# Low parts of one token mix moved from GpSimd to VectorE, and one row shift moved ahead of a weight split

### Which function is being tuned?

```python
# attention: scores only within a hash bucket of 6 bits; (B, H, S, D) = (2, 8, 768, 64)
mask = q_bucket[:, :, :, None] == k_bucket[:, :, None, :]
scores = np.where(mask, scale * np.matmul(q, k.transpose(0, 1, 3, 2)), -1e9)
attn = np.exp(scores - np.max(scores, axis=-1, keepdims=True))
x = np.matmul(attn / (attn.sum(-1, keepdims=True) + 1e-09), v)     # then heads side by side: (B, S, 512)
# token mix and gated MLP
x_prev = np.concatenate([np.zeros((B, 1, D)), x[:, :-1, :]], axis=1)
xk = mu_k * x + (1.0 - mu_k) * x_prev
xr = mu_r * x + (1.0 - mu_r) * x_prev
k = np.maximum(xk @ w_k, 0.0)
x = (k * k @ w_v) / (1.0 + np.exp(-(xr @ w_r)))
# sequence mixer and MLP
u = x + (x.transpose(0, 2, 1) @ U @ V).transpose(0, 2, 1)
out = u + np.maximum(u @ w_ch1, 0.0) @ w_ch2
```

### What does the change do?

VectorE takes over the four low parts of block 0's mix, one after each of four steps of the last rounds; GpSimd no longer has them, and waits for two of them before it writes an `xf` buffer again. `mix_block_0(3)` stands behind `denominator(p, 2)`, and `shift_low(p, 0)` ahead of `split_b_weights`. ScalarE's copy of the last mixed part goes from step -11 to step -8 of round 8.

```diff
-        MIX_STEPS = {(PAIRS - 1, 2): 0, (PAIRS - 1, 4): 1, (PAIRS - 1, 9): 2, (PAIRS, -11): 3}
+        MIX_LOW_STEPS = {(PAIRS - 1, 5): 0, (PAIRS - 1, 11): 1, (PAIRS, -10): 2, (PAIRS, -4): 3}
+        MIX_STEPS = {(PAIRS - 1, 2): 0, (PAIRS - 1, 4): 1, (PAIRS - 1, 9): 2, (PAIRS, -8): 3}
...
-            def low_of_block_0(d):
-                pool.wait_ge(mixed_hi, d + 1)
-                sub(xkl[:, d, :], xf[:, d % 2, :], xkh[:, d, :]).then_inc(mixed_lo, 1)
-
             def step(p, first=False, last=False):
...
                 if last:
-                    low_of_block_0(0)
                     mix_block_0(2)
                 split_v(p, 1, n + 1, first)
                 widen(p, 0)
-                if last:
-                    low_of_block_0(1)
-                    mix_block_0(3)
                 denominator(p, 2)
                 if last:
-                    low_of_block_0(2)
-                    low_of_block_0(3)
+                    mix_block_0(3)
+                    pool.wait_ge(mixed, DT)
+                    shift_low(p, 0)
                 split_b_weights(p, n + 2)
                 pool.wait_ge(w_split, p + 1)
-                shift_low(p, 0)
+                if not last:
+                    shift_low(p, 0)
                 widen(p, 1)
                 denominator(p, 3)
...
@@ VectorE, round_
                     if kt == 3:
                         inverse(p, u)
+                    if last and (p, m) in MIX_LOW_STEPS:
+                        mix_low(0, 1, MIX_LOW_STEPS[p, m])
```

### What does the profiler show before the change?

The page is one execution under the profiler, slowest core; times in us unless marked ns, Lnnn a source line. Parts: engine busy times, 40 slices in busy tenths (PEclk is TensorE's granted clock), DMA queues, the critical chain, the costliest instruction groups (busy, mean ns, idle before and its releaser), DMA issues.

```text
span 748.6 us, 12513 instructions
## 1 busy us (share of the span) xinstructions
PE 717.5 (96%) x3932; PEld 642.6 (86%) x3932; DVE 388.0 (52%) x739; ACT 326.2 (44%) x688; POOL 189.7 (25%) x232
## 2 busy tenths in 40 slices
PE   7679999999999997999999999999999999999998
PEld 7568888888888987988898888888998998988987
DVE  3577989999898984455564654322311131113112
ACT  1466788797888893333333444332111111111110
POOL 2071545255462794000000054435000000000000
PEclk9898999999999998999999999999999999999999
DMA  5876685666855600000001023212110020001001
GB/s 120 181 189 142 142 201 122 158 161 140 200 125 131 157 1 1 1 0 6 1 0 61 0 85 118 85 48 65 71 57 0 1 84 0 0 0 43 1 1 42
DMA packets 60143, 55.05 MB, mean 74 GB/s; under 512 B 34000, under 2 KB 48848, under 8 KB 59088
## 3 DMA queue, kind: packets, MB, share of 16 engines
q1 hardware_dynamic: 60112, 54.65, 29.1%
HBM read 23.57 MB, written 3.15 MB: 36 GB/s over the span
## 4 chain that ended last, share of the span: by engine, by line
PE 82%; DVE 4%; SPq 4%; POOL 3%; DMA 3%; issue 2%; ACT 2%; DVEq 0%; ACTq 0%; POOLq 0%
PE psum L650 74%; PE psum L666 6%; SPq L344 2%; DMA chunks<-chunks 2%; DVE row_min L1190 1%; DVE chunks L1149 1%; PE psum L744 1%; POOL chunks L481 1%; PE psum L841 1%; DMA chunks<-gx 1%; ACT o_main L967 1%; DVE xT L1211 1%; PE psum L714 1%; ACT chunks L975 1%; DVE chunks L1157 1%
## 5 line engine op out<-in xcount | busy, mean ns | idle before, releaser
L650 PE MATMUL psum<-chunks 128*128 128x512 f32 (+2 forms) x1200 | 257.1, 362 | 8.1 <-DMA chunks<-gx 6.5
L650 PEld LDWEIGHTS psum<-chunks 128*128 128x128 f32 x1200 | 213.6, 191 | 33.6 <-DMA chunks<-gx 4.3
L650 PE MATMUL psum<-uTh,chunks 128*128 128x384 f32 x512 | 141.6, 339 | 0.0
L1149 DVE TENSOR_TENSOR chunks<-psum,chunks 128x384 fp32r<-128x384 f32 x240 | 128.7, 549 | 22.4 <-ACT chunks L967 20.5
L1386 DVE SCALAR_TENSOR_TENSOR al<-psum,ah 128x384 fp32r<-128x384 f32 x64 | 35.7, 558 | 201.2 <-ACT ah L1127 201.2
L1127 ACT ACTIVATE ah<-psum 128x384 fp32r<-128x384 f32 x64 | 31.5, 492 | 221.7 <-PE psum L650 221.7
L650 PE MATMUL psum<-chunks,ah 128*128 128x512 f32 x384 | 121.9, 399 | 0.0
L650 PE MATMUL psum<-chunks,v_split 128*128 128x384 f32 x384 | 113.1, 378 | 5.7 <-ACT o_main L967 3.9
L481 POOL TENSOR_TENSOR chunks<-raw,chunks 128x512 f32 (+4 forms) x48 | 67.7, 1438 | 185.7 <-ACT chunks L967 184.4
L666 PE MATMUL psum<-ident,x 128*128 128x128 f32 x672 | 109.1, 276 | 5.5 <-DVE chunks L1149 2.4
L967 ACT CAST chunks<-psum 128x384 fp32r<-128x384 f32 x192 | 91.9, 483 | 41.5 <-PE psum L666 25.7
(11 more groups left out here) (81 smaller groups left out, 570.2 us busy)
## 6 DMA issues: line engine op xcount, KB each, us to landing
chunks<-chunks SPq DMA_DIRECT2D x16, 576.0 KB, 5.1
raw<-in_moe_w_ch_dram SPq DMA_DIRECT2D x32, 256.0 KB, 2.8
chunks<-chunks SPq DMA_DIRECT2D x16, 384.0 KB, 6.1
x<-in_q_dram SPq DMA_DIRECT2D x16, 192.0 KB, 2.9
x<-in_k_dram SPq DMA_DIRECT2D x16, 192.0 KB, 3.6
vn<-in_v_dram SPq DMA_DIRECT2D x16, 192.0 KB, 3.7
chunks<-chunks SPq DMA_DIRECT2D x16, 192.0 KB, 6.3
chunks<-in_bucket SPq DMA_DIRECT2D x16, 192.0 KB, 5.0
```

The costliest lines, as they stand in the source:

```text
L650: return nc.tensor.matmul(dst, a, b, start=start, stop=stop)
L1149: return nc.vector.tensor_tensor(dst, x, hi.bitcast(F32), ALU.subtract)
```

### How long did it take before?

| what | value |
|---|---|
| time, median of 3 runs | 750.05 us (749.12 to 750.05) |
| time of the profiled execution | 750.74 us |
| its span | 748.6 us |
| PE busy in the span | 717.5 us (96%) |
| share of the chain that ended last | PE 82%, DVE 4%, POOL 3% |
| 270 to 282 us: busy PE, DVE, ACT, POOL | 10.99, 10.23, 10.41, 11.62 of 12 us |
| 282 to 296 us: busy PE, granted clock | 10.53 of 14 us, 0.76 |
| 296 to 330 us: busy PE, granted clock | 34.00 of 34 us, 1.00 |
| one low part of the mix on POOL (L481) | 1.01 to 1.02 us |
| one subtraction of a low part on DVE (L1149) | 0.55 to 0.56 us |

### Did it help?

Run time stayed within half a per cent, down by 0.48%.

| | before | after |
|---|---|---|
| time, median | 750.05 us (5 runs, 748.28 to 751.51) | 746.04 us (5 runs, 745.31 to 746.73) |
| ratio, 95% interval | | 0.9952 (0.9932 to 0.9973) |
| span of the profiled execution | 748.6 us | 743.6 us |

By the medians the time is 4.0 us less; the interval of the ratio makes that about 2.0 to 5.1 us.

A forecast was written before the change was run, and what follows sets the result against it. TensorE bounds the kernel except at the attention's end, where GpSimd works without a gap. The MLP starts 3.7 us earlier at full clock, some 1.5 if it falls; likeliest gain 3.1 us, so 747.0 us (745.4 to 749.0).

The forecast's parts named there:

- the prediction's sum: End of the attention: MLP starts near 287 us instead of 290.73, 3.7 us earlier at full clock.
- VectorE's load: Four subtractions of 0.55 us on VectorE, busy 10.23 of 12 us, may take some of the gain.
- The way to a slower kernel that it named: VectorE 1.5 us late at both GpSimd waits, denominator near 288.4, clock falls, about 751.5 us; slower had chance 0.06.
- TensorE's wait for the copy: End of the attention: shift ends near 279.1 us, ScalarE's copy finds it done, TensorE's stand of 3.64 us goes.
- the open term: Clock at the attention's end: MLP 3.7 us earlier at full clock, some 1.5 us if it falls again.
- The new wait: Step -3 of round 8: VectorE's inverse waits for the denominator behind the split, TensorE stands about 1.5 us.
- The forecast cause: Denominator behind the weight split comes near 285.4 us, as late as before, and holds VectorE's inverse.
- two waits for VectorE: GpSimd loses about 4 us of subtractions but waits for low parts done near 268.8 and 275.4 us.
- the prediction's times: GpSimd's end of attention: last mix near 278.2 us, shift 279.1, weight split 284.8, denominator 285.4.

The follow-up runs named there:

- the order alone: The kernel before, with only the row shift moved ahead of the weight split and the four low parts left on GpSimd: 745.77 us, ratio 0.9948.

### Why was the prediction right?

The prediction was 747.0 us (745.4 to 749.0), a gain of 3.1 us; 746.04 us was measured, and the traces show the MLP's first product 3.08 us earlier, counted from GpSimd's first mix. The medians are 4.0 us apart (2.0 to 5.1), so the 0.9 us between the two gains is within the noise.

The path was as forecast: the shift comes early, the wait for it goes, and a smaller wait takes its place. That the size agrees to 0.1 us is partly luck. At full clock the prediction's sum gave 3.7 us, lowered to 3.1 us for the clock, which did not fall, and for VectorE's load. The MLP started 0.65 us later than the sum had it, mostly because the denominator behind the weight split came 0.4 us later. The way to a slower kernel that it named, VectorE late by 1.5 us at both of GpSimd's waits, did not come.

**The main cause is the place of the row shift.** Before, the shift stood behind GpSimd's weight split of 5.6 us, and TensorE stood 3.64 us for ScalarE's copy that needs it. With the shift ahead of the split and nothing else changed, the kernel took 745.77 us (ratio 0.9948, 0.9930 to 0.9967), as much as the whole change gains. With the low parts on VectorE and the shift left behind the split it took 750.22 us (ratio 1.0008, 0.9994 to 1.0022): nothing.

**The stand and the clock.** The prediction had TensorE's wait for the copy go. It went: 0.61 us is left, and the value products behind it start 2.78 us earlier (23.59 us after the first mix instead of 26.37). It gave the clock as the open term: 3.7 us gained at full clock, some 1.5 us if it falls again. It did not fall. After stands of 3.64 us (before) and 4.39 us (shift left behind the split) a pair of value matmuls took up to 0.99 us against 0.60, and the granted clock of the stretch was 0.76 and 0.88, a mean of the levels 1.2 and 2.4 GHz; in the four kernels whose longest stand there was 0.62 to 1.45 us it stayed at 1.00. From these value products to the MLP TensorE took 5.26 us before, at the fallen clock, and 3.21 us for the same matmuls and transposes at full clock without a stand (the change with the denominator ahead of the split too), so the clock gives back 2.05 us. That is from one trace: with the shift left behind the split the same stretch took 4.43 us, which makes the clock worth 1.22 us there. How often the clock falls in the kernel before is open: four of its 26 executions took only 746.4 to 747.3 us, and the trace shown here is not of one of these.

**The new wait.** The prediction said that VectorE's inverse would wait for the denominator behind the split, and TensorE some 1.5 us with it. TensorE stood 1.26 and 0.26 us, and from the value products to the MLP it took 4.96 us instead of 3.21, 1.75 us more. But two causes share this. The stand of 1.26 us was for an attention low part that VectorE did late, as its last low part of the mix took 2.63 us; the wait for the denominator, 0.89 us, came behind that. The forecast cause would have been enough: with that low part moved behind the attention the inverse waited 2.13 us for the denominator, TensorE 1.45 us, and the MLP started 28.71 us after the first mix, 28.55 with the whole change. With the denominator taken ahead of the split, which also cut the low part to 0.81 us, the MLP started at 26.80 us, and the kernel took 744.41 us (ratio 0.9930, 0.9906 to 0.9954). The denominator taken ahead with the low part left long was not run; by an estimate from the rows of the change it would bring about 0.3 us. In all, 2.78 us from the stand and 2.05 us from the clock, less 1.75 us, is the 3.08 us.

**GpSimd's saving comes back as waits.** The prediction expected this: the four subtractions, about 4 us, against two waits for VectorE. They measured 3.09 and 1.33 us, 4.42 us in all. The denominator came 26.73 us after the first mix, where the prediction's times give 26.3 and the kernel before had 25.72. Of the 1.01 us since before, 0.3 us is waits beyond the 4.1 us saved, and 0.5 us is two GpSimd instructions that became slower beside VectorE's low parts: the shift (1.02 us instead of 0.82) and the split's second subtraction (1.04 instead of 0.71). The prediction had no term for that. With the order alone the denominator came at 25.85 us and the MLP 0.87 us earlier than with the whole change, in the trace; that difference is too small for the times to show. So the part that moves work to VectorE shows no gain, and in the traces a small cost.

**What was mis-sized** are the low parts on VectorE: four of 0.55 us were forecast, 2.2 us, and they took 0.55, 0.55, 1.09 and 2.63 us, 4.82 us. The last one's delay fell for the most part into the time in which the denominator was still to come, so it cost the end little: with it moved behind the attention the kernel took 747.32 us (ratio 0.9972, 0.9958 to 0.9987), no less than with the whole change. The time before the change acts, 1.8 us less in the profiled execution after, is not counted as gain; five other traces with the same code there lie within 0.5 us of each other.

### What carries over to other kernels?

When an engine works through a queue without a gap, look for the short instruction in it that another engine waits for, and move that ahead of the long one; that alone was the whole gain here. Before work is taken off the engine, check what it will wait for instead: here 4 us less work came back as 4.4 us of waits. And after a wait is removed, look for the next instruction behind the same long one, here a denominator of 0.20 us: with it ahead too, the MLP started another 1.75 us earlier in the trace. Do not credit one cause with all of that: a second delay, VectorE's long low part, ended nearly as late and went in the same run, and a delay that is taken away alone gives only the distance to the next.

### What did the runs show of the hardware?

A VectorE subtraction with both inputs in SBUF (the mix's low part) took 0.55 us while GpSimd was idle, and otherwise ended 0.41 to 0.42 us after the GpSimd instruction that was running when it began, however long that was. With the whole change, GpSimd's subtraction of 2.36 us from 280.12 us ended at 282.48, and VectorE's, begun at 280.26, at 282.89; an addition of 1.01 us ended at 276.39, and VectorE's low part at 276.81. With the shift left behind the split GpSimd ended at 283.74, VectorE at 284.16; with the last low part behind the attention, 287.22 and 287.63. GpSimd's next instruction paid too: the split's second subtraction took 0.71 us before and 1.04 us right behind the overlap. Subtractions of the same size that read one input from PSUM took 0.54 to 0.55 us beside GpSimd's shift and its second subtraction (276.72 and 282.81 us). Timelines of POOL, then DVE, in the kernel after:

```profile
280.12 2.36 POOL L482 TENSOR_TENSOR chunks<-raw,chunks 128x1024 fp32r<-128x1024 f32 x1
282.43 1.04 POOL L482 TENSOR_TENSOR chunks<-raw,chunks 128x256 fp32r<-128x256 f32 x1
```

```profile
276.72 0.55 DVE L1144 TENSOR_TENSOR chunks<-psum,chunks 128x384 fp32r<-128x384 f32 x1
```

The Trainium skill ("SBUF — State Buffer", section "Who interferes with whom") says that a VectorE instruction with two SBUF inputs contends with a GpSimd instruction that reads SBUF. These traces agree: 2.63 us instead of 0.55, ending 0.41 us after GpSimd's. The same section calls the ports that the two share an exclusive lock. The constant 0.41 to 0.42 us behind GpSimd's end fits that.
